# Three matmul stages that stream their 384 tokens from the last to the first

**Profiler page.** How to read it: one execution, slowest core, us unless ns; L and a number is a source line. 1 busy time by engine, 2 the same in 40 slices (tenths; PEclk the granted TensorE clock), 3 DMA queues, 4 the chain that set the end, 5 groups by cost and what they waited for, 6 DMA issues and landing times.

```text
span 1670.5 us, 26819 instructions
## 1 busy us (share of the span) xinstructions
PE 1626.5 (97%) x10392; PEld 1543.1 (92%) x10392; DVE 1219.6 (73%) x1477; ACT 835.1 (50%) x1315; POOL 184.4 (11%) x185
## 2 busy tenths in 40 slices
PE   7988999999999999999999999999999899999998
PEld 5767999999999999999999999999998788888887
DVE  5767888887588754777777776776774887888876
ACT  7765555555455443444444544554553444444443
POOL 7654222220112100000000000000000000000000
PEclk9999999999999999999999999999999999999999
DMA  7894588879788455553444664424449744444442
GB/s 285 287 319 163 178 298 300 299 291 335 252 312 303 181 182 216 204 216 138 144 151 152 236 256 151 142 104 142 142 154 337 258 147 131 126 127 126 129 128 82
DMA packets 189757, 339.40 MB, mean 203 GB/s; under 512 B 14528, under 2 KB 132288, under 8 KB 189632
## 3 DMA queue, kind: packets, MB, share of 16 engines
q1 hardware_dynamic: 183520, 320.92, 55.1%
q10 hardware_dynamic: 6112, 16.78, 2.8%
HBM read 191.89 MB, written 145.75 MB: 202 GB/s over the span
## 4 chain that ended last, share of the span: by engine, by line
PE 61%; DVE 11%; DMA 7%; ACT 6%; issue 5%; SPq 2%; POOL 0%; ACTq 0%; DVEq 0%; POOLq 0%
PE pair L915 34%; PE pair L948 16%; PE pair L979 8%; PE pair L981 4%; DMA out_dram<-s 3%; DVE ring L1394 2%; ACT ring L1112 2%; DVE s L1470 1%; DMA weight_items<-out_w 1%; DVE e L1601 1%; SPq L522 1%; DMA u_elu<-e 1%; ACT e L1236 1%; DMA weight_items<-out_x 1%; DVE sum L1423 1%
## 5 line engine op out<-in xcount | busy, mean ns | idle before, releaser
L915 PE MATMUL pair<-ring,wreg 128*128 128x384 f32 x5040 | 883.4, 335 | 10.4 <-ACT s L1257 2.3
L915 PEld LDWEIGHTS pair<-ring,wreg 128*128 128x128 f32 x5040 | 875.1, 188 | 18.0 <-ACT s L1127 4.3
L979 PE MATMUL pair<-wreg,ring 128*128 128x512 f32 x1008 | 354.9, 397 | 4.0 <-DVE s L1470 1.9
L1470 DVE TENSOR_TENSOR s<-s,pair 128x768 f32<-128x768 f32 (+1 forms) x216 | 190.6, 882 | 132.1 <-PE pair L915 101.3
L981 PE MATMUL pair<-wreg,ring 128*128 128x256 f32 x1008 | 281.8, 280 | 0.0
L948 PE MATMUL pair<-ring,wreg 128*128 128x384 f32 x1512 | 262.2, 334 | 0.0
L948 PEld LDWEIGHTS pair<-ring,wreg 128*128 128x128 f32 x1512 | 262.1, 188 | 0.0
L979 PEld LDWEIGHTS pair<-wreg,ring 128*128 128x128 f32 x1008 | 189.2, 188 | 51.9 <-DVE s L1470 3.6
L1394 DVE TENSOR_TENSOR ring<-raw,ring 128x1024 fp32r<-128x1024 f32 (+1 forms) x162 | 180.4, 1132 | 73.0 <-ACT ring L1112 57.9
L981 PEld LDWEIGHTS pair<-wreg,ring 128*128 128x128 f32 x1008 | 190.0, 189 | 0.0
L1236 ACT ACTIVATE e<-e 128x768 f32<-128x768 f32 x72 | 61.0, 847 | 176.1 <-DVE e L1601 176.1
(11 more groups left out here) (113 smaller groups left out, 1598.5 us busy)
## 6 DMA issues: line engine op xcount, KB each, us to landing
wreg<-weight_items SPq DMA_DIRECT2D x70, 512.0 KB, 6.4
raw<-u_elu SPq DMA_DIRECT2D x34, 1024.0 KB, 7.4
u_gated<-ub SPq DMA_DIRECT2D x144, 192.0 KB, 3.2
weight_items<-out_w SPq DMA_DIRECT2D x50, 512.0 KB, 4.5
weight_items<-out_x SPq DMA_DIRECT2D x48, 512.0 KB, 4.9
x_raw<-x_attention SPq DMA_DIRECT2D x48, 384.0 KB, 5.5
wreg<-weight_items ACTq DMA_DIRECT2D x28, 512.0 KB, 7.1
raw_k<-u_gated SPq DMA_DIRECT2D x6, 2304.0 KB, 8.3
```

Source lines behind the costliest of these rows:

```text
L915: mm = pe.matmul(dst[:, g, 0:NT], w[:, a, cols], ring[:, slot, b, kt, :], start=(i in STARTS and kt == a == b == 0), stop=(kt == 1 and a = ...
L979: pe.matmul(dst[:, 0, :], s[:, 0, 2 * c + kt, :], w[:, :, cols], start=(i in STARTS and c == kt == 0), stop=False, skip_group_check=True)
L1470: dve.tensor_tensor(acc, acc, pp, ALU.add).then_inc(s_comb, 1)
```

**Starting point.**

- time, median of 3 (lowest to highest): 1671.91 us (1670.68 to 1673.14)
- span of the profiled execution: 1670.5 us
- TensorE busy: 1626.5 us, 97% of the span
- VectorE busy: 1219.6 us, 73%
- ScalarE busy: 835.1 us, 50%
- GpSimd busy: 184.4 us, 11%
- granted TensorE clock: 9 tenths or more in all 40 slices
- matmuls of the feature-major stages: 5040 on line 915, 1512 on line 948

**Task.**

```python
kv = np.einsum('bhsd,bhse->bhde', k, v)
out = np.einsum('bhsd,bhde->bhse', q, kv)
x = out / np.sqrt(np.mean(out * out, axis=-1, keepdims=True) + 1e-06) * g_norm   # to 4608 x 512
gate = 1.0 / (1.0 + np.exp(-(x @ w_gate)))        # 512 -> 1536
x = gate * (x @ w_val) @ w_out                    # 1536 -> 512
h = x @ w_in                                      # 512 -> 2048
y = np.where(h > 0.0, h, np.exp(np.minimum(h, 0.0)) - 1.0) @ w_out2              # 2048 -> 512
```

**Patch.** The moving operand and the destination of each matmul of the three feature-major stages get a step of -1 along tokens. Token n is still multiplied into column n; only the order in which the 384 columns pass is turned round. The weights, the buffers, the waits and the fourth stage stay as they are.

```diff
                         for a, b in PARTS:
-                            mm = pe.matmul(dst[:, g, 0:NT], w[:, a, cols], ring[:, slot, b, kt, :],
+                            mm = pe.matmul(dst[:, g, NT - 1::-1], w[:, a, cols], ring[:, slot, b, kt, ::-1],
                                            start=(i in STARTS and kt == a == b == 0),
                                            stop=(kt == 1 and a == 1), skip_group_check=i not in STARTS)
...
                             for a, b in PARTS:
-                                mm = pe.matmul(dst[:, g, 0:NT], w[:, a, cols], ring[:, slot2(vis, i, t), b, kt, :],
+                                mm = pe.matmul(dst[:, g, NT - 1::-1], w[:, a, cols],
+                                               ring[:, slot2(vis, i, t), b, kt, ::-1],
                                                start=(i in STARTS and t == kt == a == b == 0),
```

**Estimate beforehand.** The prediction took TensorE to bound the three changed stages; with 6552 matmuls at the same pace the change summed to 0 on the path, so the time would stay at 1672 us, with a range of 1667 to 1680 us.

**Effect.** The kernel now needs 1.3% more time.

The kernel became slower: 1693.98 us (median of 4, 1690.12 to 1696.02) against 1671.3 us (median of 4, a fourth execution added to the three above), a ratio of 1.0129 with a 95% interval of 1.0108 to 1.0149. That is 22.7 us, outside the forecast range. The profiled execution after the change is the fastest of the four, with a span of 1687.9 us, 17.4 us above the one of before.

The account below looks back on a forecast made before the run.

Parts of the forecast that it names:

- TensorE bounds the three stages: Gated, middle and elu stages: TensorE is the limit, busy for all of 262.00 us in the middle stage with 1513 matmuls.
- the change adds no wait: Three changed stages: waits and signals cover whole items, so no consumer can start earlier or must start later.
- if a downward stream passes one column a cycle as an upward one does, the sum is 0 on the path: Three changed stages: 6552 matmuls keep their pace, so the time stays at 1672 us.
- The milder rival: Three changed stages: small fixed cost per matmul, 6.6 us for each 1 ns; slower by over 0.2% had chance 0.25 overall.
- Nothing hidden: Three changed stages: none of a fixed cost, 6.6 us per ns, is absorbed, since TensorE has hardly any idle time.
- without a gap from its last 152 us: Gated stage: 878 matmuls in 152.00 us, a pace of 173.1 ns, taken as showing no gap.
- the 180.5 ns: Elu stage: pace of one matmul, from 364.00 us over 2017 matmuls, with 8.1 us idle.
- The strong rival: SBUF read or PSUM accumulation: half rate, 160 ns more per matmul, 1048 us, ending near 2720 us; no separate chance.

**Why the prediction was wrong.**

**That TensorE bounds the three stages was right.** The middle stage, with no idle time between its 1512 matmuls before or after, grew by 6.7 us, all of it pace: 4.4 ns more for each.

**That the change adds no wait was right.** VectorE, ScalarE and GpSimd were as busy as before, and TensorE's idle time on the gated and elu matmuls even fell, from 10.4 to 4.8 us.

**The step that failed: "if a downward stream passes one column a cycle as an upward one does, the sum is 0 on the path".** It took adjacent elements to be all that the rate depends on. The measured cause of the slowdown is the moving operand read from SBUF from its last token to its first: a matmul of 384 columns then starts 177.8 ns after the one before it instead of 173.3 ns, and there are 6552 of them. With the read alone turned round the kernel took 1693.05 us, as slow as with the whole change (1693.98); with the write to PSUM alone turned round it took 1671.73 us against 1670.72 for the kernel before, which is no difference. So the change splits cleanly: the write is free and the read is the whole cost.

**The milder rival was named, but its size was left open.** The prediction said that a small fixed cost would be 6.6 us for each ns on a matmul, with nothing hidden. The cost was 4.4 ns, and 29.1 us would follow. "Nothing hidden" was a second wrong step, in the gated and elu stages: there TensorE waited at times for operands or PSUM, and 9.4 of the 22.4 us that the pace would have added in these two went into that slack. The prediction had taken the gated stage to be without a gap from its last 152 us; the whole stage idled 4.0 us before and 1.7 after. The elu stage idled 8.1 us before and 4.9 after, and the 180.5 ns that the prediction gave as its pace has the waits in it; between them it was 173.3 ns as elsewhere. The three stages grew by 19.7 us in the profiled execution. The strong rival, half the rate and 1048 us, was far off: a matmul lost 10.7 cycles, where half the rate would have cost 384.

**The range was too narrow for what the rows held.** No row showed a downward read, and 1 ns moved the end by up to 6.6 us. A range up to 1680 us, 8 us over the forecast of 1672, allowed about 1.2 ns for a quantity of which nothing had been measured.

**What in the read costs is only partly settled.** Shown: it is the step from 16 bytes to the 16 bytes below, not the order inside them (runs of four tokens taken downward but each read upward: 177.8 ns; taken upward but each read downward: 173.3 ns), and upward runs of 64 or more tokens take it away (173.3 ns). Shown too: it isn't a fixed charge for a matmul, nor one for each column, as 320 columns pay nothing, 448 pay 4.0 ns and 512 pay 6.7 ns; and an upward read of 384 tokens that begins 4 tokens later in the ring costs 2.2 ns as well. Shown as well: in the unchanged out stage the same upward matmuls keep one of two paces, 346.7 or 353.3 ns for a pair, for long stretches of one kernel. This looks like a second regular stream of reads with which the moving read falls in or out of step. The read of the next matmul's weights is a candidate, as the pace didn't follow what VectorE and the DMA did: in the kernel before it was 173.3 ns both in 4 us with VectorE busy throughout and the DMA at 0.01 of its share, and in 10 us with VectorE at 0.40 and the DMA at 0.94. This is only argued, and one test speaks against it: taking every second column of the weights left the 4.4 ns unchanged. Reading the weights in the other direction wasn't tried. The Trainium skill, "TensorE: Matmul & The Clock Gate", section "Step-by-step: what each phase is for", says that TensorE has two independent read ports, one for the moving operand and one for the weights. By it the two wouldn't meet at the port, which speaks against this candidate too; no run here decides it, and the cause inside the read stays open.

**What to carry to other kernels.**

Have TensorE's moving operand read upward where its matmuls are back to back and long: downward cost 4.4 ns at 384 columns, 4.0 at 448 and 6.7 at 512, and nothing at 192 and 320, all measured on 4-byte elements with a new load of weights for each matmul. If an order must be turned round, turn it in the PSUM destination, which was free at 384 columns, or in runs of at least 64 columns, which were free there too. Where an engine has no gap, 1 ns on each of thousands of instructions is microseconds at the end, so a stream whose form no row shows deserves its own chance and a wider range, even if it does the same work.

**What the runs showed of the hardware.**

- Read upward from column 0, a matmul of 384 float32r columns with its own weight load took 416 cycles and one of 512 took 544, both 32 cycles above the columns; at 448 columns it was 486, 38 above, and at 192 columns 268.
- With both streams downward the distances between starts aren't even: in the middle stage they repeat as 176, 182, 176 ns (each up to 1 ns off), together 533.3 ns or 1280 cycles for three. The long one isn't tied to an operand: in the gated stage it moved to another of the three matmuls at 306, 485 and 530 us, at the first and the last of these beside a wait, and stayed there until the next move.
- The start address of an upward read matters at some offsets: 384 columns from 4 or 32 elements further in took 175.5 and 176.0 ns, from 2, 8, 16 or 64 elements 173.3 ns, and 380 columns took 171.1 ns from column 0 and 176.7 ns from column 2.
- Weights at a spacing of 16 bytes made a load 330 ns instead of 188, and a matmul then started every 233.3 ns instead of 173.3.
- The unchanged out stage took 361.4 to 366.5 us in the profiles of four kernels. The waits don't explain it: TensorE was idle there 4.0 us before and 4.8 us after, though after was the shorter by 2.6 us. Its pace does: a pair of matmuls of 512 and 256 columns took 346.7 or 353.3 ns (832 or 848 cycles) in turn for long stretches, on average 350.9 ns before, 347.6 ns after, and 352.7 and 353.2 ns with the read or the write alone turned round. Over 1008 pairs, 3.3 ns less are 3.4 us. What picks one of the two paces, no run shows.
